# A mixture-of-experts layer whose input rows are turned by DMA in SBUF instead of by TensorE, and whose results leave PSUM raw

### What is the reference?

```python
X = np.fft.fft(np.fft.fft(x, axis=1), axis=2).real       # x: (8, 3072, 256) -> 24576 rows of 256

def _moe_ref(x, w_gate, w1, w2):                          # first layer
    logits = x @ w_gate
    expert_idx = np.argmax(logits, axis=1)
    ...                                                   # gate_w = softmax(logits)[expert]
    for e in range(E):                                    # E = 8, F = 1024
        h = np.maximum(x[mask] @ w1[e], 0.0)
        out[mask] = gate_w[mask, None] * (h @ w2[e])

def _moe2_ref(x, expert_emb, tau, w1, w2):                # second layer
    logits = (x / norm(x)) @ (expert_emb / norm(expert_emb)).T / tau
    ...                                                   # then as in the first layer
```

### What was edited?

The float32 rows are split into halves as they arrive, in SBUF, two blocks ahead (`xparts`); two DMA transposes per block, from SBUF to SBUF on the queue that SyncE feeds, turn them into `xT`. TensorE's transposes go. One ScalarE instruction copies a block's results and gate scores from PSUM to `raw`; squares, routing and the scaled halves read that copy, and the scale is applied as each half is made. VectorE's wait for the squares moves behind its first two routing steps, and its last blocks of the layer are unrolled.

```diff
 def load(b, par):      # SyncE
-    sp.wait_ge(sm["t_done"] if first_layer else sm["h_done"], (b - 1) * (1 if first_layer else 4))
+    sp.wait_ge(sm["x_lo"] if first_layer else sm["h_done"], (b - 1) * (1 if first_layer else 4))
...
+def turn(b, par):
+    wait_alone(sp, sm["sp_passed"], sm["x_lo"], b + 1)
+    if later(b, 2):
+        wait_alone(sp, sm["sp_passed"], sm["h_done"], 4 * (b - 1))
+    for r in range(2):
+        sp.dma_start(xT[:, par].rearrange("p q c n -> p (q c) n")[:, :, r * P:(r + 1) * P], xparts[:, par, r],
+                     transpose=True).then_inc(sm[f"t_in{par}"], 16)
+
+def turn_load(b, par):
+    turn(b - 1, 1 - par)
+    load(b, par)
...
     load_w(sp, 0, 0)
     load_w(sp, 0, 1)
-    load(2, 0)
+    turn(0, 0)
+    turn_load(2, 0)
...
 def up(b, par, m):     # TensorE; its turn(b, par, m) and the calls of it are gone
-    pe.wait_ge(sm["x_hi"], b + 1)
-    pe.wait_ge(sm["x_lo"], b + 1)
+    pe.wait_ge(sm[f"t_in{par}"], 32 * (m + 1))
...
 def x_part(b, par, m): # ScalarE
-    act.wait_ge(sm["t_done"], b + 1)
-    s.activation(xT[:, par, 0], t_ps[:], ACT.Identity).then_inc(sm["x_hi"], 1)
+    act.wait_ge(sm[f"x_in{par}"], 16 * (m + 1))
+    if later(b, 2):
+        act.wait_ge(sm[f"t_in{par}"], 32 * m)
+    s.activation(xparts[:, par, :, 0:D], xin[:, par, :, 0:D], ACT.Identity).then_inc(sm["x_hi"], 1)
...
+def rows_raw(b, par):
+    act.wait_ge(sm["y_done"], b + 1)
+    if later(b, 2):
+        act.wait_ge(sm["rows_lo"], b - 1)
+    s.activation(raw[:, par], y_ps[:, :, 0:W2C], ACT.Identity).then_inc(sm["rows_out"], 1)
...
 def rows_high(b, par, m):
-    s.activation(parts[:, par, :, 0:D], scaled[:], ACT.Identity).then_inc(sm["rows_hi"], 1)
+    for r in range(2):
+        last = s.activation(parts[:, par, r, 0:D], raw[:, par, r, 0:D], ACT.Identity, scale=sc[:, 3, r:r + 1])
+    last.then_inc(sm["rows_hi"], 1)
...
 def step(...):         # ScalarE, order of a block
+    rows_raw(b - 2, par)
-    squares(b - 2)
+    squares(b - 2, par)          # now reads raw
     ...                          # h_part 0 to 3; rows_part after h_part 0 is gone in this layer
-    x_part(b + 1, 1 - par)
+    x_part(b + 2, par, m + 1)
...
 def x_part(b, par):    # VectorE
-    v.tensor_tensor(xT[:, par, 1], t_ps[:], xT[:, par, 0], ALU.subtract).then_inc(sm["x_lo"], 1)
+    v.tensor_tensor(xparts[:, par, :, D:], xin[:, par, :, 0:D], xparts[:, par, :, 0:D],
+                    ALU.subtract).then_inc(sm["x_lo"], 1)
...
 def rows_low(b, par):
-    v.tensor_tensor(parts[:, par, :, D:2 * D], scaled[:], parts[:, par, :, 0:D],
-                    ALU.subtract).then_inc(sm["rows_lo"], 1)
+    for r in range(2):
+        last = v.scalar_tensor_tensor(parts[:, par, r, D:2 * D], raw[:, par, r, 0:D], sc[:, 3, r:r + 1],
+                                      parts[:, par, r, 0:D], ALU.mult, ALU.subtract)
+    last.then_inc(sm["rows_lo"], 1)
...
 def epilogue_a(b, par, total=None):
-    dve.wait_ge(sm["y_done"], b + 1)
-    dve.wait_ge(sm["sumsq"], 2 * b + 2)
+    dve.wait_ge(sm["rows_out"], b + 1)
...
-    ch.step(v.tensor_reduce(sc[:, 11, :], y_ps[:, :, D:W2C], AX.X, ALU.max))
-    ch.step(v.tensor_tensor(rt[:, 0], y_ps[:, :, D:W2C], sc[:, 11, :].unsqueeze(2).to_broadcast([P, 2, E]), ALU.subtract))
+    ch.step(v.tensor_reduce(sc[:, 11, :], raw[:, par, :, D:W2C], AX.X, ALU.max))
+    ch.step(v.tensor_tensor(rt[:, 0], raw[:, par, :, D:W2C], sc[:, 11, :].unsqueeze(2).to_broadcast([P, 2, E]), ALU.subtract))
+    dve.wait_ge(sm["sumsq"], 2 * b + 2)
     scale_of_norm(ch, nc, sc[:, 3, :], sc[:, 5, :], XEXP, sc[:, 1, :])
```

More of the change, by code:

```diff
@@ L1286, in moe_phase @@
         xin = sb("xin", [P, 2, 2, ROW])
+        xparts = sb("xparts", [P, 2, 2, 2 * D], F16)
     else:
@@ L1293, in moe_phase @@
     if first_layer:
-        scaled = sb("scaled", [P, 2, D])
+        raw = sb("raw", [P, 2, 2, W2C])
     tailA = sb("tailA", [P, 2, 2, 2])
@@ L1313, in moe_phase @@
         names += (
-            "t_done", "x_hi", "x_lo", "rows_hi", "rows_lo", "rows_end", "sumsq", "root", "fac", "exp", "cnt", "tri",
+            "sp_passed", "x_hi", "x_lo", "rows_hi", "rows_lo", "rows_end", "sumsq", "root", "fac", "exp", "cnt", "tri",
             "pos", "ready", "w_in0", "w_in1", "w_sumsq", "w_all", "w_scale", "w_hi", "w_lo", "w_out", "dvW", "winv",
@@ L1371, in _ @@
                 load_w(sp, 0, 1)
-                load(2, 0)
-                load(3, 1)
-                load(4, 0)
-                load(5, 1)
+                turn(0, 0)
+                turn_load(2, 0)
+                turn_load(3, 1)
+                turn_load(4, 0)
+                turn_load(5, 1)
                 def group(e):
                     for i in range(GROUP):
-                        load(GROUP * e + (6 + i), i % 2)
+                        turn_load(GROUP * e + (6 + i), i % 2)
                         if i % STEPS == STEPS - 1:
@@ L1390, in _ @@
                 rest = 2
+            fetch = turn_load if first_layer else load
             if rest < NB - 1:
                 with sp.Fori(0, (NB - 1 - rest) // 2) as j:
-                    load(2 * j + rest, 0)
-                    load(2 * j + (rest + 1), 1)
-            load(NB - 1, 0)
+                    fetch(2 * j + rest, 0)
+                    fetch(2 * j + (rest + 1), 1)
+            fetch(NB - 1, 0)
+            if first_layer:
+                turn(NB - 1, 0)
             if first_layer:
@@ L1403, in _ @@
             t = nc.tensor
[L1405 to L1417, removed]
             def up(b, par, m):
@@ L1447, in down @@
                 if later(b, 1):
-                    pe.wait_ge(sm["rows_out"], 2 * b)
+                    pe.wait_ge(sm["rows_out"], b if first_layer else 2 * b)
                 if n is not None:
@@ L1478, in block @@
                 counts(b - 2)
-                turn(b + 1, 1 - par, m)
                 down(b - 1, 1 - par, n)
@@ L1485, in weights_in @@
                     pe.wait_ge(w_ready[b], 32)
-            turn(0, 0, 0)
             weights_in(0)
             up(0, 0, 0)
-            turn(1, 1, 0)
             weights_in(1)
             up(1, 1, 0)
-            turn(2, 0, 1)
             down(0, 0)
@@ L1525, in _, with x_part @@
             s = nc.scalar
-            def x_part(b, par):
-                if not first_layer:
-                    return
-                act.wait_ge(sm["t_done"], b + 1)
-                s.activation(xT[:, par, 0], t_ps[:], ACT.Identity).then_inc(sm["x_hi"], 1)
+            def x_part(b, par, m):
+                act.wait_ge(sm[f"x_in{par}"], 16 * (m + 1))
+                if later(b, 2):
+                    act.wait_ge(sm[f"t_in{par}"], 32 * m)
+                s.activation(xparts[:, par, :, 0:D], xin[:, par, :, 0:D], ACT.Identity).then_inc(sm["x_hi"], 1)
             def h_part(b, par, i):
@@ L1543, in rows_part, with squares @@
                 act.wait_ge(sm["scale"], b + 1)
[L1544 to L1547, removed]
+                if later(b, 2):
                     act.wait_ge(sm[f"sc{par}"], 32 * m)
                 for r in range(2):
-                    dst = scaled[:, r] if first_layer else xout[:, par, r, :]
-                    s.activation(dst, y_ps[:, r, 0:D], ACT.Identity, scale=sc[:, 3, r:r + 1]).then_inc(sm["rows_out"], 1)
+                    s.activation(xout[:, par, r, :], y_ps[:, r, 0:D], ACT.Identity, scale=sc[:, 3, r:r + 1]).then_inc(sm["rows_out"], 1)
+            def rows_raw(b, par):
+                act.wait_ge(sm["y_done"], b + 1)
+                if later(b, 2):
+                    act.wait_ge(sm["rows_lo"], b - 1)
+                s.activation(raw[:, par], y_ps[:, :, 0:W2C], ACT.Identity).then_inc(sm["rows_out"], 1)
             def rows_high(b, par, m):
-                act.wait_ge(sm["rows_out"], 2 * b + 2)
+                act.wait_ge(sm["scale"], b + 1)
                 if later(b, 2):
                     act.wait_ge(sm[f"sc{par}"], 32 * m)
-                s.activation(parts[:, par, :, 0:D], scaled[:], ACT.Identity).then_inc(sm["rows_hi"], 1)
-            def squares(b):
-                act.wait_ge(sm["y_done"], b + 1)
+                for r in range(2):
+                    last = s.activation(parts[:, par, r, 0:D], raw[:, par, r, 0:D], ACT.Identity, scale=sc[:, 3, r:r + 1])
+                last.then_inc(sm["rows_hi"], 1)
+            def squares(b, par):
+                act.wait_ge(sm["rows_out"], b + 1)
                 if later(b, 1):
@@ L1567, in squares @@
                 for r in range(2):
-                    s.activation(sq[:, r], y_ps[:, r, 0:D], ACT.Square, accum_out=sc[:, 5, r:r + 1]).then_inc(sm["sumsq"], 1)
+                    s.activation(sq[:, r], raw[:, par, r, 0:D], ACT.Square, accum_out=sc[:, 5, r:r + 1]).then_inc(sm["sumsq"], 1)
             def exps(b):
@@ L1588, in step @@
             def step(b, par, m, up=True, turn=True, ep=True):
+                split = first_layer and (not isinstance(b, int) or b + 2 < NB)
                 reload = first_layer and isinstance(b, int)
```

(30 more changed lines are left out.)

### What does the profiler show before the change?

One profiled execution on the slowest core, in us unless ns is written; L12 is line 12 of the kernel. 1 busy time (PEld: TensorE's weight loads), 2 busy tenths in 40 slices (PEclk: granted clock), 3 DMA queues, 4 the chain that ended last, 5 costly groups with the idle time before them and its releaser, 6 DMA issues. The chain is left out here.

```text
span 2717.2 us, 77989 instructions
## 1 busy us (share of the span) xinstructions
PE 2531.7 (93%) x21544; PEld 2177.5 (80%) x21545; DVE 1589.5 (58%) x5502; ACT 1137.6 (42%) x2732; POOL 727.4 (27%) x722
## 2 busy tenths in 40 slices
PE   6989539999999999999999959999999999999997
PEld 3666428888888888888888848888888888888886
DVE  5776768888787888787878843333333333333332
ACT  1555655555555555555555522323222222323232
POOL 0577632222222222222222211111112121212111
PEclk9999769999999999999999979999999999999999
DMA  8685741222222222222221544121212121221210
GB/s 267 210 245 173 261 138 43 78 78 79 79 79 74 77 72 79 78 79 69 79 79 60 214 139 52 47 53 47 53 47 52 47 53 45 50 50 48 49 47 22
DMA packets 220912, 243.81 MB, mean 90 GB/s; under 512 B 152640, under 2 KB 175180, under 8 KB 215248
## 3 DMA queue, kind: packets, MB, share of 16 engines
q1 hardware_dynamic: 186416, 136.87, 18.5%
q0 software_dynamic: 30944, 87.54, 10.1%
q10 hardware_dynamic: 3392, 17.84, 1.8%
HBM read 117.14 MB, written 101.87 MB: 81 GB/s over the span
## 5 line engine op out<-in xcount | busy, mean ns | idle before, releaser
L1460 PE MATMUL m_y_ps<-wall,m_h 128*128 x9888 | 1135.2, 275 | 21.1 <-DVE m_h L1679 10.8
L1436 PE MATMUL m_h_ps<-m_xT,wall 128*128 128x256 f16 x9888 | 1116.5, 273 | 18.5 <-DMA m_xT<-rows 15.2
L1460 PEld LDWEIGHTS m_y_ps<-wall,m_h 128*128 128x128 f16 x9888 | 959.6, 98 | 167.0 <-issue 35.3
L1436 PEld LDWEIGHTS m_h_ps<-m_xT,wall 128*128 x9888 | 968.9, 98 | 134.2 <-issue 19.7
L1539 ACT ACTIVATE m_h<-m_h_ps 128x512 f16<-128x512 f32 x824 | 481.6, 598 | 882.4 <-PE m_h_ps L1436 881.6
L1679 DVE SCALAR_TENSOR_TENSOR m_h<-m_h_ps,m_h 128x512 f16<-128x512 f32 x824 | 550.8, 689 | 370.9 <-ACT m_h L1539 359.0
L1864 POOL DMA_INDIRECT rows<-m_xout,m_dest x206 | 229.9, 1116 | 883.2 <-DVE m_xout L1685 849.9
L1864 POOL DMA_INDIRECT out<-m_xout,m_dest x206 | 201.8, 980 | 905.4 <-ACT m_xout L1551 872.0
L535 POOL DMA_INDIRECT rows<-rowbuf,dest x192 | 206.3, 1075 | 89.2 <-issue 44.5
L1568 ACT ACTIVATE m_sq<-m_y_ps 128x256 f32<-128x256 f32 x206 | 77.2, 380 | 344.3 <-PE m_y_ps L1460 339.2
L1698 DVE TENSOR_SCALAR m_sc<-m_tailB,winv 128x2 f32<-128x2 f32 x103 | 23.5, 229 | 272.3 <-PE m_y_ps L1460 272.3
(11 more groups left out here) (228 smaller groups left out, 1844.7 us busy)
## 6 DMA issues: line engine op xcount, KB each, us to landing
m_xin<-rows SPq DMA_DIRECT2D x103, 258.0 KB
m_wf<-in_moe_w SPq DMA_DIRECT2D x32, 512.0 KB, 5.8
w_parts<-m_wparts SPq DMA_DIRECT2D x16, 1024.0 KB, 8.7
wall<-w_parts ACTq DMA_DIRECT2D x16, 1024.0 KB, 5.8
wall<-in_moe_w SPq DMA_DIRECT2D x28, 512.0 KB, 7.5
wall<-in_x_direct SPq DMA_DIRECT2D x7, 1536.0 KB, 12.4
wall<-in_x_mirror POOLq DMA_DIRECT2D x7, 1536.0 KB, 12.7
w2t<-in_w_turned SPq DMA_DIRECT2D x16, 512.0 KB, 4.1
```

The source lines that it names most:

```text
L1436: last = t.matmul(h_ps[:, f // 2, f % 2, :], w[:, wp, c, f * P:(f + 1) * P], xT[:, par, xp, c, :], start=(n == 0), stop=(n == 3 * KC - 1))
L1460: last = t.matmul(y_ps[:, r, 0:cols], h[:, par, hp, f, r * P:(r + 1) * P], w[:, wp, f, 0:cols], start=(n == 0), stop=(n == 3 * FC - 1))
```

### How long did it take before?

| what | value |
|---|---|
| time, median of 3 runs | 2715.64 us (2714.64 to 2719.44) |
| profiled execution, its own time | 2719.32 us |
| its span in the profile | 2717.2 us |
| TensorE (PE) busy over the span | 2531.7 us (93%) |
| VectorE (DVE) busy | 1589.5 us (58%) |
| ScalarE (ACT) busy | 1137.6 us (42%) |
| GpSimd (POOL) busy | 727.4 us (27%) |
| four transposes a block on TensorE (line 1416) | 65.7 us, 412 of them |

### Did it help?

The kernel needs nearly the same time, 0.36% more.

The changed kernel takes 2728.67 us (median of 7 runs, 2724.63 to 2731.43), the kernel before on the same chips 2718.70 us (7 runs, 2714.64 to 2720.87). The ratio is 1.0036, with a 95% interval of 1.0027 to 1.0046: about 10 us slower, where 71 us less had been forecast. (The first layer's last counts start at 1593.9 us before and at 1603.3 us after, not at about 1500 us.)

The account below looks back on a forecast made before the run. TensorE was taken to bound the first layer, VectorE close behind. Saving 0.65 to 0.75 us in each of 103 blocks (67 to 77 us), against 5 to 8 us once at the start, gave 2648 us, range 2627 to 2688.

Parts of the forecast that it names:

- TensorE sets the pace, since it is busy 388.3 of 400 us, and the 0.63 us a block that come off it are all on the path.: First layer: TensorE bounds a block at 11.76 us; removing its four float32 transposes saves 0.63 us, leaving 11.13.
- The forecast also had TensorE's idle time shrink: First layer: TensorE's 0.34 us a block of idle time would go in part, towards 10.79 us a block.
- VectorE has 0.79 us a block of slack, its longest wait.: First layer: without its 26.7 us wait before the maximum over the gate scores, VectorE needs about 10.98 us a block.
- VectorE gets about 0.1 us more a block.: First layer: splitting the 686 ns subtraction that makes the low halves in two adds 0.1 us to VectorE's block.
- Both engines end near 11.0 to 11.1 us a block, by the mean work of each.: First layer: TensorE and VectorE both end there, 0.65 to 0.75 us a block less, 67 to 77 us over 103 blocks.
- The first turns cost 5 to 8 us once.: First layer's start: the first DMA transposes stand behind the weight loads, an estimated 5 to 8 us once.
- The DMA transposes stay hidden in steady state.: First layer: two DMA transposes a block start over a block ahead of use, so they should be hidden.
- a loop of loads and turns of 12.3 us: First layer's single queue: such a loop would lose 0.54 us a block, about 2771 us; chance of slower 0.08.

### Why was the prediction wrong?

The main cause: in the first layer TensorE and VectorE hand each block back and forth, and time taken off TensorE came back as TensorE's own waiting. Where a block waits for nobody it became 0.47 us shorter on TensorE (11.16 to 10.69 us), but TensorE's listed waits grew from 26.2 to 62.2 us between 500 and 1500 us, 0.42 us in each of some 86 blocks, and the mean block stayed at 11.67 us after 11.63. After the change it is mainly VectorE's steps that the blocks wait for, and the change made these longer.

Three runs show it. With VectorE's low halves narrowed in the changed kernel, 0.65 us a block less of its busy time and nothing changed on TensorE, the kernel took 2694.48 us, 34 us less. With the four transposes put back on TensorE as a mere load, 47 us by what they cost an unhindered block, it took 2736.20 us, 9 us more (ratio to the kernel before 1.0069 against 1.0036), and a block took 11.70 us, 0.03 more; of the 33 us of waits that they filled, some 20 were no wait for VectorE but the load of a register, the expert's index, which TensorE's transposes had covered before. With that load moved out of the way, in the changed kernel without the transposes, the wait for VectorE's counts grew from 18.6 to 46.2 us, a block still took 11.65 us, and the kernel took 2723.49 us, 6 us less. Before the change VectorE held the blocks only in part: 43 of 96 blocks ran at TensorE's own pace, and the same narrowing of VectorE's work gave 13 us (2706.87 us).

Point by point:

- *TensorE sets the pace, since it is busy 388.3 of 400 us, and the 0.63 us a block that come off it are all on the path.* This was the step that failed: nothing of it was gained. 0.63 us was the busy time of the transposes; an unhindered block lost 0.47, and 0.42 of that came back as waits. The forecast also had TensorE's idle time shrink, and it grew. In the stretch from 500 to 1500 us of the kernel before, and of the kernel after, the windows show the other engines beside it:

```profile
500.00:1500.00 1000.00, 973.54 (x8781) 851.59 (x8780) 811.02 (x3385) 528.70 (x1430) 255.80 (x256) 1.00 0.23 75
```

```profile
500.00:1500.00 1000.00, 937.36 (x8414) 815.38 (x8412) 819.77 (x3461) 547.59 (x1426) 257.56 (x258) 1.00 0.37 97
```

  By the second column, weight loads, TensorE was at 852 and VectorE (third column) at 811 of 1000 us before; after the change they are at 815 and 820. The Trainium skill says in "Perfetto Trace Analysis", section "Identifying the Most-Contended Engine", that matmul busy time is not a good measure of headroom, and that the share of peak arithmetic and the busy share of the weight loads are to be set beside the occupancy of the other engines. These rows are in line with it: by that measure the two engines were nearly level, and the change put VectorE in front. They don't prove the order, as weight loads took only 35.54 of 40 us (89%) where TensorE was never idle:

```profile
420.00:460.00 40.00, 40.00 (x369) 35.54 (x368) 32.66 (x137) 22.48 (x61) 8.93 (x10) 1.00 0.15 46
```

- *VectorE has 0.79 us a block of slack, its longest wait.* That wait, 26.7 us in 34 blocks, was taken as time that could be given up. After the change it is still 23.1 us, 15.5 of it labelled "issue", a wait for nothing that the profile shows; in the kernel before 16.8 us already bore that label. About half of it is the closing of VectorE's loop, once every 12 blocks and so three times in that stretch; in the changed kernel one such branch is at 847.9 us and the next instruction of the routing at 851.8 us, 4.02 us after VectorE's last work. The same closings stand in the kernel before, so they are no part of the difference, but of the wait that was counted as slack. The Trainium skill says in "Runtime: NRT & Kernel Launch", section "Instruction fetch mechanics", that a taken branch to a target outside the prefetched window halts an engine until the code is fetched. The changed kernel's trace agrees: after the six branches that go back, VectorE's next work starts 3.6 to 4.2 us later, after the seventh, which leaves the loop, 0.1 us later. In each of the six gaps, and not after the seventh, the queue that carries instructions moves one or two packets 0.7 to 1.3 us after the branch; for the gap at 847.99 to 851.00 us:

```profile
q14 instruction: 2, 0.02, 1.3%
```

  That the gap would go with the fetch was not tested here.

- *VectorE gets about 0.1 us more a block.* It gets 0.19 us by busy time, 0.27 by durations: two scaled instructions of 477 ns for one of 686. With the one instruction back, and the scaling on ScalarE, the kernel took 2720.69 us (1.0003), 9 us less than with the change as it was made. That term alone is nearly as large as the whole measured loss.

- *Both engines end near 11.0 to 11.1 us a block, by the mean work of each.* The mean block stayed at 11.67 us. (Before the change it was 11.63 by the trace; the forecast had 11.76, from 34 blocks counted in 400 us.) TensorE needs VectorE's counts of a block two earlier as soon as a block's first matmuls are through, 5.2 us, and VectorE can't begin before the results that it routes are there. A VectorE step that is long, by a weight half of 1.28 us or by the loop's closing, makes TensorE wait; a short one makes VectorE wait. Neither can work far ahead, so a mean slack on either side is not time that can be had. This reading fits the size of the cuts, but was not tested by itself: 0.65 us a block off VectorE gave 0.36, and a part of the rest appeared as waits for ScalarE (2.1 to 16.9 us between 500 and 1500 us). How the remainder divides was not settled.

- *The first turns cost 5 to 8 us once.* 4.6 us by the trace, and 5 us by the run with the first turns ahead of the weight loads (2723.92 us, 1.0018). Mechanism and size were nearly right; nothing paid for it.

- *The DMA transposes stay hidden in steady state.* They did: no engine waits for them between 700 and 1100 us. The way in which the forecast saw the kernel become slower, a loop of loads and turns of 12.3 us, did not happen.

One cost was not foreseen: TensorE's transposes had covered the register load of the expert's index ahead of the results; without them 23.1 us of TensorE's waits between 500 and 1500 us stand there, and with that load moved ahead of the counts they went, for 6 us less (1.0013 against 1.0036). So the loss of 10 us stands beside three costs, of 9 (the low halves), 6 (the register load) and 5 us (the start), and a gain from TensorE's freed time of 9 us at most. Each was measured by itself; that they add was not shown.

### What carries over to other kernels?

Where two engines hand a block back and forth, ask of each what its block takes when it waits for nobody, count how many blocks run at that pace, and look at the long steps that make the other wait; matmul busy time of 97% didn't say that all of a cut on TensorE would be gained. Before work is taken off an engine, put some on: here a load of 47 us that nobody reads cost 9 us or less. Look then at which waits it filled, as some can be the engine's own. A wait counts as slack only if what ends it would come earlier, which "issue" at a loop's end would not.

### What did the runs show of the hardware?

A DMA transpose from SBUF to SBUF of 128 rows was issued in 1.25 us, one of 256 rows from DRAM in 1.27. With the weight loads behind it, the first matmul started 4.0 us after the first turn's issue (385.35 to 389.34 us); with them ahead of it, 8.0 us (386.47 to 394.44 us). The closing of VectorE's loop held it for about 4 us, six times in the layer. After TensorE had waited 1.3 and 0.7 us there, its clock was granted at 1.2 instead of 2.4 GHz for 3.4 us, and 48 matmuls took 7.25 instead of 5.58 us.
